# One sum on VectorE in place of a copy there and two subtractions on GpSimd, in a Strassen-style feed-forward stage

**Profiler page.** How to read it: one execution, slowest core, us unless ns; L and a number is a source line. 1 busy time by engine, 2 the same in 40 slices (tenths; PEclk the granted TensorE clock), 3 DMA queues, 4 the chain that set the end, 5 groups by cost and what they waited for, 6 DMA issues and landing times.

```text
span 863.9 us, 13876 instructions
## 1 busy us (share of the span) xinstructions
PE 829.7 (96%) x5184; PEld 672.1 (78%) x5184; DVE 580.2 (67%) x879; ACT 372.4 (43%) x786; POOL 467.1 (54%) x372
## 2 busy tenths in 40 slices
PE   8999999999999999979699999989999998999998
PEld 6888877777877877867477777768877776888886
DVE  6775644544445443368588888888888788766664
ACT  4745433433433433345644344543344445433434
POOL 4525323233134220346877798887677887677641
PEclk9999999999999999998999999999999999999999
DMA  7814223132132111001011120113011101311001
GB/s 260 267 58 141 79 75 91 53 92 74 53 104 72 51 45 42 24 1 55 0 55 55 55 55 21 35 38 104 25 38 37 38 19 38 110 36 38 19 1 73
DMA packets 46786, 54.57 MB, mean 63 GB/s; under 512 B 3936, under 2 KB 37792, under 8 KB 46720
## 3 DMA queue, kind: packets, MB, share of 16 engines
q1 hardware_dynamic: 46624, 53.65, 20.5%
q10 hardware_dynamic: 96, 0.05, 0.0%
HBM read 47.78 MB, written 4.72 MB: 61 GB/s over the span
## 4 chain that ended last, share of the span: by engine, by line
PE 79%; DVE 9%; issue 6%; ACT 3%; POOL 2%; DMA 1%; SPq 1%; DVEq 0%; POOLq 0%; ACTq 0%
PE h_b L737 9%; PE h_b L739 8%; PE h_b L738 8%; PE h_b L611 6%; PE h2y_b L611 5%; PE h_b L612 5%; PE h_b L613 5%; PE h2y_b L612 5%; PE h2y_b L613 5%; PE y_b L611 3%; PE y_b L612 3%; PE y_b L613 3%; PE at_b L574 3%; PE at_b L597 3%; DVE x L1280 2%
## 5 line engine op out<-in xcount | busy, mean ns | idle before, releaser
L436 POOL TENSOR_TENSOR rd<-rbuf,PR 112x256 f32<-112x256 f32 x47 | 41.9, 891 | 195.4 <-PE at_b L605 168.0
L541 POOL TENSOR_TENSOR hA<-hA,xraw 128x512 f32<-128x512 f32 x36 | 46.7, 1297 | 104.9 <-DVE hA L1384 104.9
L611 PE MATMUL h_b<-xh,Wh 128*128 128x512 f32 (+1 forms) x246 | 93.0, 378 | 1.5 <-DVE Wl L1171 1.4
L1031 ACT CAST hh<-hB 128x512 fp32r<-128x512 f32 x54 | 33.6, 622 | 139.0 <-DVE hB L1402 137.3
L612 PE MATMUL h_b<-xl,Wh 128*128 128x512 f32 (+1 forms) x246 | 89.8, 365 | 0.0
L613 PE MATMUL h_b<-xh,Wl 128*128 128x512 f32 (+1 forms) x246 | 89.2, 363 | 0.0
L737 PE MATMUL h_b<-XRh,Wh 128*128 128x512 f32 x192 | 78.1, 407 | 10.6 <-DVE hA L1394 3.6
L737 PE MATMUL h_b<-xh,Wh 128*128 128x512 f32 x204 | 80.4, 394 | 8.1 <-ACT xraw L1044 5.1
L1116 DVE COPY_PREDICATED A<-mask,at_b 128x512 f32<-128x512 uint32 x46 | 34.3, 745 | 75.9 <-issue 53.6
L739 PE MATMUL h_b<-xh,Wl 128*128 128x512 f32 x204 | 80.1, 393 | 0.0
L738 PE MATMUL h_b<-xl,Wh 128*128 128x512 f32 x204 | 80.1, 393 | 0.0
(11 more groups left out here) (186 smaller groups left out, 2190.7 us busy)
## 6 DMA issues: line engine op xcount, KB each, us to landing
wst<-in_gv SPq DMA_DIRECT2D x36, 384.0 KB, 3.3
kbuf<-in_kT SPq DMA_DIRECT2D x24, 256.0 KB, 3.5
rbuf<-in_rT SPq DMA_DIRECT2D x24, 256.0 KB, 4.0
knbuf<-in_k SPq DMA_DIRECT2D x24, 192.0 KB, 2.6
vbuf<-in_v SPq DMA_DIRECT2D x24, 192.0 KB, 3.9
x<-in_wA SPq DMA_DIRECT2D x6, 768.0 KB, 7.1
rnbuf<-in_r SPq DMA_DIRECT2D x22, 192.0 KB, 2.4
out_t<-x SPq DMA_DIRECT2D x4, 768.0 KB, 5.8
```

The lines of the kernel that those rows point to most:

```text
L436: nc.gpsimd.tensor_tensor(rd[0:R, q % 3], rbuf[0:R, q // 2 % RING, own(q), :], PR[0:R, own(q), :], ALU.mult).then_inc(r_prepped, 1)
L541: nc.gpsimd.tensor_tensor(sum22, sum22, m2_copy, ALU.subtract).then_inc(m32_ready, 1)
L611: nc.tensor.matmul(bank[:, 0:n], hi, xhi, start=first, stop=False)
```

**Timings so far.**

| what | value |
|---|---|
| median of 3 runs | 865.95 us |
| the profiled execution, its time | 865.65 us |
| its span | 863.9 us |
| PE busy | 829.7 us (96%) |
| DVE (VectorE) busy | 580.2 us (67%) |
| ACT (ScalarE) busy | 372.4 us (43%) |
| POOL (GpSimd) busy | 467.1 us (54%) |
| from 430 to 864 us of the span: PE / DVE / POOL busy | 419.26 / 342.86 / 311.83 us |
| the GpSimd subtraction at L541, mean | 1297 ns |

**Task.**

```python
attn_out = _attn_ref(r, k, v, w, u)                      # a linear-attention recurrence, B=4 H=8 S=768 D=48
x = attn_out.transpose(0, 2, 1, 3).reshape(3072, 384)
h = np.maximum(np.maximum(x @ w1, x @ w2), x @ w3)       # first feed-forward, 768 wide
x = h @ w_out
rms = np.sqrt(np.mean(x * x, axis=-1, keepdims=True) + 1e-06)
xn = x / rms * rms_g                                     # second feed-forward, 1536 wide
g = xn @ w_gate
silu = g * (1.0 / (1.0 + np.exp(-g)))
val = xn @ w_val
return (silu * val @ w_out).astype(np.float32)
```

**Change tried.** The fifth product, read by ScalarE into `m5_copy` as before, is added by VectorE to the second product as that is read from its bank, and the sum `m52` is what the third and the fourth product have subtracted. Before, VectorE copied the second product, subtracted one of the copies from each of the two, and GpSimd subtracted the other. The waits move with them: the copy's wait for its predecessor's readers is now on VectorE's own semaphores, and the take of the second product waits for ScalarE's copy of the fifth.

```diff
-        m5_copy, m2_copy, val1 = xraw[:, 0, :], xraw[:, 1, :], xraw[:, 2, :]
+        m5_copy, m52, val1 = xraw[:, 0, :], xraw[:, 1, :], xraw[:, 2, :]
...
-                pool.wait_ge(m3_taken, m + 1)
-                nc.gpsimd.tensor_tensor(sum22, sum22, m2_copy, ALU.subtract).then_inc(m32_ready, 1)
-                pool.wait_ge(m4_taken, m + 1)
-                nc.gpsimd.tensor_tensor(sum11[m % 2], sum11[m % 2], m5_copy, ALU.subtract).then_inc(m45_ready, 1)
...
                 act.wait_ge(m5_ready, m + 1)
-                wait(act, m45_ready, m)
+                wait(act, m2_taken, m)
                 nc.scalar.copy(m5_copy, X_b).then_inc(m5_taken, 1)
...
                 dve.wait_ge(m2_ready, m + 1)
-                wait(dve, m32_ready, m)
-                nc.vector.tensor_copy(m2_copy, Y_b).then_inc(m2_taken, 1)
+                dve.wait_ge(m5_taken, m + 1)
+                wait(dve, m4_taken, m)
+                nc.vector.tensor_tensor(m52, Y_b, m5_copy, ALU.add).then_inc(m2_taken, 1)
                 dve.wait_ge(m3_ready, m + 1)
-                nc.vector.tensor_tensor(sum22, X_b, m5_copy, ALU.subtract).then_inc(m3_taken, 1)
+                dve.wait_ge(m2_taken, m + 1)
+                nc.vector.tensor_tensor(sum22, X_b, m52, ALU.subtract).then_inc(m3_taken, 1)
                 dve.wait_ge(m4_ready, m + 1)
-                nc.vector.tensor_tensor(sum11[m % 2], Y_b, m2_copy, ALU.subtract).then_inc(m4_taken, 1)
+                nc.vector.tensor_tensor(sum11[m % 2], Y_b, m52, ALU.subtract).then_inc(m4_taken, 1)
...
                 dve.wait_ge(m1_ready, m + 1)
-                dve.wait_ge(m32_ready, m + 1)
+                dve.wait_ge(m3_taken, m + 1)
                 nc.vector.tensor_tensor(sum22, X_b, sum22, ALU.add).then_inc(m1_taken, 1)
...
                 dve.wait_ge(g1_ready, m + 1)
-                dve.wait_ge(m45_ready, m + 1)
+                dve.wait_ge(m4_taken, m + 1)
                 nc.vector.tensor_tensor(sum11[m % 2], X_b, sum11[m % 2], ALU.add).then_inc(g1_taken, 1)
```

More of the change, by code:

```diff
@@ L251, in build @@
         m5_taken, m2_taken, m3_taken, m4_taken = sem("m5_taken"), sem("m2_taken"), sem("m3_taken"), sem("m4_taken")
-        m32_ready, m45_ready, m1_taken, v2_ready = sem("m32_ready"), sem("m45_ready"), sem("m1_taken"), sem("v2_ready")
+        m1_taken, v2_ready = sem("m1_taken"), sem("v2_ready")
         silu2_ready, v1_taken, prod2_ready, g1_taken = (sem("silu2_ready"), sem("v1_taken"), sem("prod2_ready"),
```

**Outcome.** New time over old: 0.9874, so faster.

The changed kernel takes 855.62 us (median of four runs, 854.85 to 856.27) against 866.23 us for the kernel before in the same comparison: ratio 0.9874, 95% interval 0.9857 to 0.9892, or 10.6 us less. The forecast was 861.3 us, in a range of 857.8 to 865.2: the direction was right, the gain forecast (4.7 us) less than half of the measured one.

A forecast was written before the change was run, and what follows sets the result against it. TensorE was taken to set the pace, with 11.5 us of waits as ceiling. The 1.9 us, most of 3.6 us and 1.3 us made 6.5 us at best, discounted to 4.7 us: 861.3 us, range 857.8 to 865.2.

The forecast's parts named there:

- TensorE sets the pace at 11.56 us per unit: In the 36 units, a steady unit was said to last 11.56 us with TensorE's matmuls back to back.
- the subtractions cost nothing in steady units: In a steady unit, with matmuls back to back, GpSimd's subtractions were said to cost no time.
- the takes come late because VectorE's side work is slowed by GpSimd: Takes of m1 and m2: VectorE, in order, has side work before them that runs long while GpSimd is busy.
- GpSimd would start on the next weights about 4 us earlier: GpSimd, relieved of about 3 us per unit, would start weight work about 4 us earlier and finish before the side work.
- the add costs what the copy did: VectorE's add from PSUM, in place of its copy, was to take the copy's 0.69 us.
- the new wait for ScalarE's copy hardly binds: At VectorE's take of m2: ScalarE's copy of m5 had ended 0.1 us before VectorE began on m2.
- I take a quarter, 1.3 us: Of the 4.2 us waits at the two token span changes and the smaller waits, 1.3 us was to be gained.
- So 11.5 us is the ceiling: TensorE's idle waits in the units, some 11.5 us from 430 to 864 us, were taken as the most to gain.
- The 1.9 us for the take of m2: TensorE's waits for VectorE's take of m2 (L1382), 1.9 us in total, were all to go.
- most of the 3.6 us for that of m1: TensorE's waits for the take of m1 (L1394), each at most 0.6 us, were mostly to go through shorter side work.
- The discount: The best-case sum of 6.5 us was cut to 4.7 us for overlaps that only move.

**Why the prediction was wrong in size.**

The forecast was 4.7 us of gain, to 861.3 us (range 857.8 to 865.2); 10.6 us were measured. The main cause of the gain is that GpSimd no longer subtracts whole tiles beside VectorE's instructions with two SBUF operands, which stand in front of the takes that TensorE waits for. Three measurements show it. With two GpSimd subtractions per unit put back on dead tiles, on which nobody waits, the kernel took 866.12 us, as before the change (866.05 us in that comparison). With GpSimd kept nearly as busy by 80 writes of a single column it took 855.93 us, as the changed kernel (855.62 us). And the same two normalisations took 3.48 us before the change, 3.48 us with the dead subtractions, 2.63 us after the change and 1.41 us beside the column writes.

The Trainium skill, "SBUF — State Buffer", section "Who interferes with whom", says that a VectorE instruction with two SBUF inputs contends with a GpSimd instruction that reads SBUF and not with one that only writes it, and that one with at most one SBUF input does not contend outside the two-port modes. The traces agree as far as they go: 1.74 against 0.71 us for one normalisation beside GpSimd instructions that read tiles and beside ones that only write, though these wrote single columns and no run sets whole-tile writes there; and 0.68 us for the take of m1 from its bank whatever GpSimd did.

Point by point:

- That TensorE sets the pace at 11.56 us per unit and that the subtractions cost nothing in steady units: right. The pitch is 11.56 us after the change too.
- That the takes come late because VectorE's side work is slowed by GpSimd: right, and the cause of the whole gain. That GpSimd would start on the next weights about 4 us earlier: right (1.70 us behind the copy of m5, before 5.77).
- That the add costs what the copy did and the new wait for ScalarE's copy hardly binds: right. The add took 690 ns, it waited 0.3 us in all for ScalarE's copies, and TensorE's matmuls waited for no take of m2 after the change.
- The step of the sum that failed is "Of the 4.2 us [the idle time at the changes of token span] and the smaller waits [...] I take a quarter, 1.3 us". The loss in the four pitches there was 11.5 us and fell to 3.6 us, 7.9 us back. VectorE makes the low parts of mixed tokens there, each from two tiles, in one row with the takes; at the first change they took 1.78, 1.77, 1.16 and 1.49 us before and 1.49, 1.22, 1.17 and 0.68 us after. In the two profiled executions, by the matmuls' starts, 2.8 of the 7.9 us are the two long waits, which fell from 2.1 to 0.7 us; 3.3 us are matmuls at the lower clock level behind them, which behind the shorter waits were not there; 0.9 us is the take of m1 and 0.7 us the low part that the next unit needs.
- "So 11.5 us is the ceiling" failed with it, though the measured 10.6 us lie below it: it took idle time for loss. The pitches of the units show 20.5 us over the steady pace. Three things make most of the difference in the trace before. First, a matmul's modelled end lies 0.39 us behind its start while the next starts 0.23 us behind it, so every gap is some 0.16 us longer from start to start than its idle time: the 19 gaps add up to 14.3 us over the steady distance. Second, the first two matmuls behind a gap start 0.30 to 0.34 instead of 0.23 us apart. Third, behind the two waits of 2.1 us, 16 matmuls ran at the lower clock level, at 3.3 us of loss. With eight filler matmuls in each of these waits the kernel before took 864.58 us, 1.5 us less (0.5 to 2.5), so this third part is real and on average perhaps smaller.
- The 1.9 us for the take of m2 and most of the 3.6 us for that of m1: the mechanism held. Outside the changes of span the loss fell from 9.0 to 4.3 us, 4.7 us back. The sum had 5.2 us for the two takes ahead of the discount, up to 1.2 of them in waits for m1 that stand at the changes of span.
- The discount, 6.5 us at best made into 4.7: overlaps that only move are real. The weight work now falls on the low part of the first product (1.75 us, before 1.32). In one unit it lands on the low part of a token tile (2.35 us, before 0.98), and that pitch got worse, 1.82 us over where it had been 0.45. With 30 single columns written ahead of it the weight work starts 2.35 us later in each unit, and the kernel took 853.04 us, 2.6 us less than the changed one; so overlaps of this kind cost about as much as the discount allowed. They were outweighed by the term above.

In sum 12.5 us of loss went in the profiled executions; the medians differ by 10.6 us. The profiled execution before had reached the loop earlier than any other of the study, 1.7 us ahead of the one after, in code that the change does not touch, which accounts for most of the difference.

**What to carry to other kernels.**

Where an engine works to a steady pace, take the loss from the pitch of its repeating unit and not from its idle time: here 20.5 us against 11.5. Where one engine runs a long row of small instructions in order, what its neighbour does beside it counts as much as what it does itself: two GpSimd subtractions per unit, awaited by nobody, cost 10 us through the VectorE instructions with two SBUF operands. Before moving or removing such work, mark those instructions, and try to place GpSimd's work on tiles beside the ones that take an operand from PSUM, which stayed at 0.68 to 0.69 us beside it.

**What the runs showed of the hardware that was not expected.**

- GpSimd wrote 34 and 46 single columns in 1.19 and 1.58 us, about 0.034 us apart, though the profile gives each a duration of 0.10 us. A filler sized by the duration came out at 1.1 us instead of 3.
- A VectorE normalisation of 128x512 took 0.71 us beside GpSimd's writes of single columns and 1.74 us beside its subtractions of tiles, more than twice as long.
- After waits of TensorE of 2.1 us the granted clock fell to its lower level for eight matmuls (0.43 us apart) in three of four cases (two in the kernel before, one of two with the dead subtractions); after the waits of 1.3 to 1.8 us at the same places in four other kernels, in none of eight; after waits that 8 filler matmuls cut to 0.25 and 0.27 us, in none of two.
